# Slices 7, 10, 13, 14 and 15 of the first layer's weights: low parts on VectorE in place of GpSimd

## The chip, the cores and the metric

One NeuronCore of a Trainium2 chip runs the whole program. The metric is device microseconds of one execution, median over the runs. Engines: PE is TensorE, DVE is VectorE, ACT is ScalarE, POOL is GpSimd, SP is the engine whose queue issues the DMAs.

## What is computed

A gated linear attention (batch 4, 8 heads, 768 positions, head size 48) is followed by two feed-forward layers with different activation functions. In the reference, cut to what matters:

```python
for t in range(S):
    state = f[:, :, t, :, None] * state + np.einsum('bhd,bhe->bhde', k[:, :, t], v[:, :, t])
    y[:, :, t] = np.einsum('bhd,bhde->bhe', q[:, :, t], state)
x = y.transpose(0, 2, 1, 3).reshape(3072, 384)
h = x @ w_in                                         # first layer, 384 -> 2048
x = (np.maximum(h, 0) + np.log1p(np.exp(-np.abs(h)))) @ w_out   # 2048 -> 384
h = x @ w_in2                                        # second layer
out = np.where(h >= 1, h, np.where(h <= -1, 0, (h + 1) ** 2 / 4)) @ w_out2
```

All of it is float32. The kernel gets the precision of float32 out of matmuls in a shorter format by splitting each operand into a high part (a rounded copy) and a low part (the original less the high part) and adding three products: high x high, high x low, low x high.

## The kernel before

The 3072 tokens are worked on in 8 groups of 384 (three attention units of 128 tokens each). A layer has 16 slices t of 128 hidden columns. For each group and slice, `up` (9 matmuls into `h_ps`), the activation function on ScalarE and VectorE, and `down` (9 matmuls into `y_ps`) are done; `down(t)` runs one slice after `up(t + 1)`, as the body of each group issues `up(slot)` and then `down(slot - 2)`. The code spells the order of each engine out by hand and ties the engines together with counting semaphores.

Weights come as slices of 128 x 768 numbers (up and down part together), slices 0 to 15 for the first layer, 16 to 31 for the second. `load_w(m)` on SP's queue brings slice m into one of six buffers `w_raw`; before load m + 6 may be issued, slice m must have been split (`slice_split`). `split_w(m)` on ScalarE (L611) writes the high part `w_hi`; `split_w(m)` on VectorE (L819) or on GpSimd (L395) writes the low part `w_lo`. Which of the two does it, is decided by `pool_splits(m)`, and four places ask it: the two `split_w`, and the waits in `slice_split`, which PE's `up` (before it uses a slice) and SP's `load_w` go through. Each of the two engines has a semaphore of its own, `w_done` and `w_done_pool`, and a wait is for the number of slices up to m that this engine has done.

The start of the kernel matters here. `first_group` gives the order in which all engines go through the attention units of group 0 (`prep`, `main`) and the first thirteen slices: each engine takes from this list what is its own. After it, VectorE does `gated(0, 0, 0)` (the activation function's last step, L726, output `gate`) and `split_lo(0, 0)` (L742, output `g_lo`), and then `rest_of_first`: `prep(1, 0, 3)` and the slices 13, 14 and 15. On VectorE `prep(1, 0, 3)` is three instructions (L771, L773, L776), and on GpSimd it is the multiplication of `q` by `inv` (L390). Only after that comes the body of group 0, which on VectorE begins with `gated(0, 0, 1)` and `split_lo(0, 1)`.

PE, in the meantime, has issued `up(0)`, `up(1)`, and then in the body `up(2)`, `down(0)`, `up(3)`, `down(1)`, attention matmuls of group 1 (L471 and L482, `main` step 0), `up(4)`, `down(2)` and so on. `up(n)` waits for `g_done` of slice n - 2, since its bank of `h_ps` must have been read; `down(n)` waits for `glo_done` of slice n.

In the text, `gated(1)`, `g_hi(1)`, `g_lo(1)`, `up(3)` and so on stand for the work on slice t of group 0, layer 0. The part of `g_hi` is done on ScalarE (L599): it waits for `gated(t)` and is waited for by `split_lo(t)`.

Of the kernel before, what the change touches and what calls it, by code (L numbers as in the profile page):

```python
# [16 lines left out]
FT = DF // P  # L17
# [20 lines left out]
def build(nc, qkf, v, w, out, x_mid):  # L38


    with ExitStack() as ctx:
# [213 lines left out]

        def pool_splits(m):

            return m in (1, 4, 7, 10, 13, 14, 15, 2 * FT - 2, 2 * FT - 1)

        def slice_split(eng, m):  # L260

            if pool_splits(m):
                eng.wait_ge(w_done_pool, sum(pool_splits(i) for i in range(m + 1)))
            else:
                eng.wait_ge(w_done, sum(not pool_splits(i) for i in range(m + 1)))
# [694 lines left out]
```

## Time and profile before

| | us |
|---|---|
| runs | 984.65, 984.26, 2411.18 |
| median of the runs | 984.65 |
| the profiled execution's span | 980.0 |

| engine | busy us | share of the span |
|---|---|---|
| PE, matmuls | 950.8 | 97% |
| DVE | 552.1 | 56% |
| ACT | 477.0 | 49% |
| POOL | 87.6 | 9% |

The span runs from the first to the last instruction of the profiled execution; the time of a run holds in addition what lies around it. One of the three runs, 2411.18, stands alone far above the two others. PE is busy nearly all the time, but not in the first 70 us: by the page, the mean granted clock of PE in the second fortieth of the span (24.5 to 49 us) is 0.5, in the first and third 0.9, and from there on 0.9 or more.

### The profile page before, as it was taken

What the parts mean: (1) busy time and instruction counts of PE and PEld (TensorE: products, weight loads), DVE (VectorE), ACT (ScalarE), POOL (GpSimd) and SP (SyncE); (2) the same over time, 40 slices, a digit from 0 to 9 for tenths busy, and PEclk for the clock granted to TensorE, in tenths of its full rate; (3) what the DMA queues carried; (4) which work ended last, traced back from release to release, by engine and by line L of the source; (5) the groups of instructions that cost most, each with busy time, mean ns of one, the idle gap of its engine ahead of it and who ended that gap; (6) DMA issues with size and microseconds to landing.
All of it is one profiled execution on the core that took longest, in us unless ns stands there. A gap on an engine that the chain in (4) does not pass through costs nothing.

```text
span 980.0 us, 16612 instructions
## 1 busy us (share of the span) xinstructions
PE 950.8 (97%) x5912; PEld 933.2 (95%) x5912; DVE 552.1 (56%) x1057; ACT 477.0 (49%) x1001; POOL 87.6 (9%) x71
## 2 busy tenths in 40 slices
PE   6879999999999999999999999999999999999997
PEld 3779999999999999999999999999999999999996
DVE  6875556465556465565644665555555555555553
ACT  3455665565656565656557853333333333333322
POOL 4341102011111011110100010000000000000000
PEclk9599999999999999999999999999999999999999
DMA  8813121211213031212202310101010101010000
GB/s 195 227 29 65 34 58 34 57 36 33 58 40 58 28 66 33 57 33 76 78 2 68 128 65 1 49 2 48 0 48 0 48 0 48 0 49 1 25 1 28
DMA packets 16716, 46.62 MB, mean 48 GB/s; under 512 B 2048, under 2 KB 8192, under 8 KB 16640
## 3 DMA queue, kind: packets, MB, share of 16 engines
q1 hardware_dynamic: 16640, 45.62, 17.8%
q8 instruction: 46, 0.75, 0.3%
q14 instruction: 30, 0.25, 0.1%
HBM read 36.18 MB, written 9.44 MB: 47 GB/s over the span
## 4 chain that ended last, share of the span: by engine, by line
PE 94%; DVE 3%; ACT 1%; issue 1%; DMA 1%; POOL 0%; SPq 0%; DVEq 0%; ACTq 0%; POOLq 0%
PE h_ps L416 14%; PE y_ps L416 13%; PE y_ps L418 13%; PE y_ps L417 13%; PE h_ps L417 13%; PE h_ps L418 13%; PE a_ps L503 4%; PE a_ps L482 2%; PE a_ps L499 2%; PE c_ps L489 1%; PE c_ps L471 1%; PE b_ps L509 1%; DVE dec L761 1%; DVE g_lo L742 1%; DMA v_sb<-v 1%
## 5 line engine op out<-in xcount | busy, mean ns | idle before, releaser
L742 DVE TENSOR_TENSOR g_lo<-gate,g_hi 128x384 fp32r<-128x384 f32 x256 | 162.2, 634 | 344.9 <-ACT g_hi L599 344.9
L416 PE MATMUL h_ps<-x_hi,w_hi 128*128 128x384 f32 x768 | 263.6, 343 | 4.0 <-DVE gate L726 2.6
L417 PE MATMUL h_ps<-x_lo,w_hi 128*128 128x384 f32 x768 | 257.2, 335 | 0.0
L418 PE MATMUL h_ps<-x_hi,w_lo 128*128 128x384 f32 x768 | 257.1, 335 | 0.0
L587 ACT ACTIVATE soft<-h_ps 128x384 f32<-128x384 f32 x128 | 63.0, 492 | 258.6 <-PE h_ps L418 258.5
L416 PEld LDWEIGHTS h_ps<-x_hi,w_hi 128*128 128x128 f32 x768 | 144.5, 188 | 9.0 <-DVE gate L726 3.5
L417 PEld LDWEIGHTS h_ps<-x_lo,w_hi 128*128 128x128 f32 x768 | 144.5, 188 | 0.0
L418 PEld LDWEIGHTS h_ps<-x_hi,w_lo 128*128 128x128 f32 x768 | 144.3, 188 | 0.0
L583 ACT ACTIVATE soft<-h_ps 128x384 f32<-128x384 f32 x128 | 63.0, 492 | 148.7 <-PE h_ps L418 148.5
L599 ACT ACTIVATE g_hi<-gate 128x384 fp32r<-128x384 f32 x256 | 131.8, 515 | 5.8 <-DVE gate L726 3.9
L416 PE MATMUL y_ps<-g_hi,w_hi 128*128 128x384 f32 x384 | 129.0, 336 | 4.8 <-DVE g_lo L742 4.8
L418 PE MATMUL y_ps<-g_hi,w_lo 128*128 128x384 f32 x384 | 129.1, 336 | 0.0
L416 PE MATMUL y_ps<-w_hi,g_hi 128*128 128x384 f32 x384 | 128.5, 335 | 0.4 <-DVE g_lo L742 0.3
L417 PE MATMUL y_ps<-g_lo,w_hi 128*128 128x384 f32 x384 | 128.8, 335 | 0.0
L418 PE MATMUL y_ps<-w_hi,g_lo 128*128 128x384 f32 x384 | 128.3, 334 | 0.0
L417 PE MATMUL y_ps<-w_lo,g_hi 128*128 128x384 f32 x384 | 128.3, 334 | 0.0
L416 PEld LDWEIGHTS y_ps<-g_hi,w_hi 128*128 128x128 f32 x384 | 72.5, 189 | 5.1 <-DVE g_lo L742 5.1
L734 DVE SCALAR_TENSOR_TENSOR gate<-soft,h_ps 128x384 f32<-128x384 f32 x128 | 70.9, 554 | 4.4
L416 PEld LDWEIGHTS y_ps<-w_hi,g_hi 128*128 128x128 f32 x384 | 72.1, 188 | 1.0 <-DVE g_lo L742 1.0
L418 PEld LDWEIGHTS y_ps<-g_hi,w_lo 128*128 128x128 f32 x384 | 72.5, 189 | 0.0
L417 PEld LDWEIGHTS y_ps<-g_lo,w_hi 128*128 128x128 f32 x384 | 72.5, 189 | 0.0
L418 PEld LDWEIGHTS y_ps<-w_hi,g_lo 128*128 128x128 f32 x384 | 72.1, 188 | 0.0
(84 smaller groups left out, 1168.7 us busy)
## 6 DMA issues: line engine op xcount, KB each, us to landing
qkf_sb<-qkf SPq DMA_DIRECT2D x48, 288.0 KB, 4.7
w_raw<-w SPq DMA_DIRECT2D x32, 384.0 KB, 4.6
v_sb<-v SPq DMA_DIRECT2D x24, 192.0 KB, 4.8
x_mid<-y_sb SPq DMA_DIRECT2D x8, 576.0 KB, 3.2
x_in<-x_mid SPq DMA_DIRECT2D x8, 576.0 KB, 4.1
out<-y_sb SPq DMA_DIRECT2D x8, 576.0 KB, 3.3
```

The lines of the kernel that those rows point to most:

```text
L416: nc.tensor.matmul(out_ap, hi1, hi2, start=start, stop=False, skip_group_check=True)
L417: nc.tensor.matmul(out_ap, hi1, lo2, start=False, stop=False, skip_group_check=True)
L418: return nc.tensor.matmul(out_ap, lo1, hi2, start=False, stop=stop, skip_group_check=True)
L471: mm = nc.tensor.transpose(c_ps[:, p * ROWS:(p + 1) * ROWS], k[0:ROWS, p, :], ident[0:ROWS, 0:ROWS])
L482: mm = nc.tensor.matmul(bank[:, p * P:(p + 1) * P], k[a:a + D, p, :], q[a:a + D, p, :], start=True, stop=True, skip_group_check=True)
L499: nc.tensor.matmul(a_ps[:, c], q[0:ROWS, p, :], state[0:ROWS, p, :], start=(p == 0), stop=False, skip_group_check=True)
L503: mm = nc.tensor.matmul(a_ps[:, c], scores[:, a, p, :], v_sb[:, j, c], start=False, stop=True, skip_group_check=True)
L583: nc.scalar.activation(s, h, ACT.Abs).then_inc(abs_done, 1)
L587: nc.scalar.activation(s, h, ACT.Relu, bias=1.0).then_inc(abs_done, 1)
L599: nc.scalar.activation(g_hi[:, t % 2, :], gate[:, t % 2, :], ACT.Copy).then_inc(ghi_done, 1)
L734: nc.vector.scalar_tensor_tensor(out=g, in0=s, scalar=0.25, in1=h, op0=ALU.mult, op1=ALU.max).then_inc(g_done, 1)
L742: nc.vector.tensor_tensor(g_lo[:, t % 2, :], gate[:, t % 2, :], g_hi[:, t % 2, :].bitcast(F32), ALU.subtract).then_inc(glo_done, 1)
```

## The change

In `pool_splits`, the slices 7, 10, 13, 14 and 15 are taken out. GpSimd keeps slices 1 and 4 of the first layer and 30 and 31 of the second; VectorE does the others. Since all four places ask the same function, the counts for which PE and SP wait move with it. The subtraction is the same, and its place in each engine's order is that of `split_w(m)` in `first_group` and `rest_of_first`.

```diff
         def pool_splits(m):
 
-            return m in (1, 4, 7, 10, 13, 14, 15, 2 * FT - 2, 2 * FT - 1)
+            return m in (1, 4, 2 * FT - 2, 2 * FT - 1)
```

## Rows read from the trace of the kernel before

**Rows 1.** Window of the steady stretch: each engine's busy time, granted clock, DMA share.
```profile
core 0: us, PE busy (x) PEld busy (x) DVE busy (x) ACT busy (x) POOL busy (x), PEclk, DMA share, GB/s
70.00:570.00 500.00, 497.12 (x3326) 489.27 (x3325) 278.51 (x559) 308.72 (x646) 53.06 (x39) 1.00 0.21 52
```

**Rows 2.** Timeline of VectorE: start, length, line, operation, count, idle before.
```profile
36.86 0.96 DVE L819 TENSOR_TENSOR w_lo<-w_raw,w_hi 128x768 fp32r<-128x768 f32 x1
...
39.33 2.70 DVE L819 TENSOR_TENSOR w_lo<-w_raw,w_hi 128x768 fp32r<-128x768 f32 x2
41.95 0.54 DVE L812 TENSOR_TENSOR x_lo<-h_ps,x_hi 128x384 fp32r<-128x384 f32 x1
42.42 2.09 DVE L819 TENSOR_TENSOR w_lo<-w_raw,w_hi 128x768 fp32r<-128x768 f32 x1
45.45 0.74 DVE L797 TENSOR_TENSOR state<-c_ps,state 48x192 f32<-48x192 f32 x2 [0.94 <-PE a_ps L503]
...
49.66 2.90 DVE L819 TENSOR_TENSOR w_lo<-w_raw,w_hi 128x768 fp32r<-128x768 f32 x2
...
55.95 0.55 DVE L726 SCALAR_TENSOR_TENSOR gate<-h_ps,soft 128x384 f32<-128x384 f32 x1
57.91 5.22 DVE L742 TENSOR_TENSOR g_lo<-gate,g_hi 128x384 fp32r<-128x384 f32 x1 [1.41 <-ACT g_hi L599]
```

**Rows 3.** Timeline of GpSimd, 36 to 66 us.
```profile
38.52 1.82 POOL L395 TENSOR_TENSOR w_lo<-w_raw,w_hi 128x768 fp32r<-128x768 f32 x1 [6.86 <-ACT w_hi L611]
41.10 2.60 POOL L395 TENSOR_TENSOR w_lo<-w_raw,w_hi 128x768 fp32r<-128x768 f32 x1 [0.76 <-ACT w_hi L611]
49.82 1.92 POOL L387 TENSOR_TENSOR qkf_sb<-qkf_sb,dec 112x512 f32<-112x512 f32 x1 [6.13 <-DVE dec L761]
56.12 1.30 POOL L390 TENSOR_TENSOR qkf_sb<-qkf_sb,inv 112x512 f32<-112x512 f32 x1 [4.37 <-DVE inv L776]
57.36 5.35 POOL L395 TENSOR_TENSOR w_lo<-w_raw,w_hi 128x768 fp32r<-128x768 f32 x3
```

**Rows 4.** Timeline of PE, 56 to 71 us.
```profile
56.29 0.34 PE L418 MATMUL y_ps<-g_hi,w_lo 128*128 128x384 f32 x1
56.56 0.45 PE L416 MATMUL h_ps<-x_hi,w_hi 128*128 128x384 f32 x1
...
63.19 0.69 PE L416 MATMUL y_ps<-g_hi,w_hi 128*128 128x384 f32 x1 [4.79 <-DVE g_lo L742]
...
66.23 0.62 PE L471 MATMUL c_ps<-ident,qkf_sb 112*128 112x112 f32 x4
...
67.87 0.44 PE L416 MATMUL h_ps<-x_hi,w_hi 128*128 128x384 f32 x1
...
69.54 0.33 PE L416 MATMUL y_ps<-g_hi,w_hi 128*128 128x384 f32 x1
...
71.10 0.93 PE L489 MATMUL c_ps<-v_sb,k_tok 128*112 128x96 f32 x8
```

**Rows 5.** Timeline of SP's queue, loads of weight slices, 40 to 47.5 us.
```profile
41.19 1.30 SPq L281 DMA_DIRECT2D w_raw<-w  x3
```

**Rows 6.** Timeline of ScalarE, 54 to 58 us.
```profile
54.24 2.30 ACT L611 ACTIVATE w_hi<-w_raw 128x768 fp32r<-128x768 f32 x3
...
57.37 0.51 ACT L599 ACTIVATE g_hi<-gate 128x384 fp32r<-128x384 f32 x1
```

**Rows 7.** Windows for the granted clock; columns as in group 1.
```profile
17.00:18.80 1.80, 0.03 (x3) 0.01 (x1) 1.69 (x4) 1.77 (x5) 0.82 (x1) 1.00 1.03 401
26.00:29.90 3.90, 0.06 (x1) 0.00 (x0) 3.76 (x8) 1.29 (x3) 1.59 (x3) 0.86 1.00 242
29.90:49.00 19.10, 18.49 (x86) 16.72 (x87) 15.61 (x22) 8.65 (x14) 6.18 (x4) 0.50 0.77 224
58.40:63.20 4.80, 0.01 (x1) 0.01 (x1) 4.80 (x2) 1.31 (x3) 4.32 (x3) 0.97 0.00 2
63.20:66.50 3.30, 3.30 (x12) 3.20 (x13) 3.02 (x8) 0.94 (x2) 1.00 (x1) 0.52 0.00 0
```

## Prediction

> **What bounds the kernel now.** I read the windows by stage first [rows 1]. Between 70 and 570 us the matmul engine (PE) is busy 497.12 of 500.00 us, at a granted clock of 1.00. There PE sets the pace and nothing the change touches runs, but for what is not changed (slices 30 and 31). VectorE has 278.51 busy of 500, so it has room. Whatever the change does must therefore happen in the first 70 us, where PE waits for others, and it reaches the end of the kernel as a plain shift of PE's stream: a microsecond by which `up(0, 0, 4, 0)` starts earlier or later is a microsecond of span.
>
> Next, what PE waits for there. Its timeline [rows 4] has one large wait, 4.79 us, for `g_lo`: `down(0)` issues its last matmul at 56.29, `up(3)` starts at 56.56 and needs 1.67 us (as 67.87 to 69.54), to 58.23, then nothing until `down(1)` at 63.19. The VectorE timeline shows why [rows 2]: `split_lo` (L742) for t=1 starts at 57.91 and takes 5.22 us, where `gate`, of the same size, takes 0.55. The GpSimd timeline [rows 3] shows three slice subtractions in a row, 57.36 to 62.71. VectorE finishes 0.42 us after the last of them, at 63.13. So a VectorE subtraction with both inputs in SBUF does not run beside a GpSimd one; it is held until GpSimd lets go, and GpSimd with a queue of ready work doesn't let go between its instructions.
>
> **Part 1, slices 7 and 10 (39 to 45 us).** Removed: GpSimd's 1.82 us at 38.52 and 2.60 at 41.10 [rows 3] (the second began by waiting for VectorE: its end is 43.70). Added to VectorE: two subtractions of 0.96 us [rows 2]. An instruction starts some 0.08 before the end of the one in front (39.33 + 2.70 = 42.03, the next at 41.95), so each costs 0.88. But the same removal takes away two stalls there: slices 6 and 8 took 2.70 where two free ones take 1.84, and slice 9 took 2.09 where 0.96 is normal. New order from 39.33: slices 6, 7, 8, then `x_lo` (0.47 from 41.95 to 42.42), then 9 and 10: 39.33 + 5 x 0.88 + 0.47 + 0.08 = 44.28. Before, it was 42.42 + 2.09 = 44.51. The next VectorE instruction is released by PE at 45.45, so 1.2 us of slack cover this part: cost nothing. Without that cover each microsecond would delay `x_lo` of the third unit and `up(0)` one for one. SP's queue: load 13 waits for slice 7, load 12 in front of it for slice 6; loads 12, 13 and 14 go from 41.19 on, the last when slice 8 is done at 42.03 [rows 5]. After the change slice 6 is done at 40.29, slice 7 at 41.17, slice 8 at 42.05: no load is later by more than some hundredths. Load 15 is behind them and waits in addition for the third attention unit, whose matmuls PE ends at 45.45. ScalarE takes slices 13 to 15 only at 54.24 [rows 6]. Nothing.
>
> **Part 2, slices 13 to 15 (55.95 to 65 us).** Removed: three subtractions on GpSimd, 5.35 us, and with them the 4.7 us hold on `g_lo`. Added: the three stand in VectorE's stream *ahead* of `gated` for t=1, which started at 55.95 [rows 2]. Their `w_hi` are ready in time (ScalarE 54.24 to 56.54, [rows 6]). Who is delayed: `gated(1)` releases `up(3)` on PE (it waits for `g_done`) and `g_hi(1)` on ScalarE, which releases `g_lo(1)`, which releases `down(1)`. Step by step:
>
> - Slice 13 starts at 55.95. GpSimd's `q` multiplication (L390) becomes ready at 56.12 and wants the same access. The trace has this very pattern at 49.66: two VectorE subtractions of slices queued, a GpSimd multiplication issued 0.16 us after the first started. VectorE took 2.90 for the pair, GpSimd 1.92 instead of 1.3, so GpSimd went in between. A second case: GpSimd's 41.10 went in ahead of slice 9 at 42.42. I take the pair at 2.90: slices 13 and 14 end at 58.85. The bounds: 1.84 if GpSimd doesn't get in, and 0.4 more if it got in ahead of slice 13 (57.42 + 3 x 0.88 + 0.08 = 60.14 for the end of slice 15, against 59.73 below).
> - Slice 15: 58.77 to 59.73. `gated(1)`: 59.65 to 60.20 (0.55). PE starts 0.06 later, as 56.50 to 56.56 before: `up(3)` at 60.26.
> - `g_hi(1)` takes 0.51, the handovers 0.03 each (57.88 to 57.91): 60.23 to 60.74, `g_lo(1)` 60.77 to 61.33. GpSimd is idle by then.
> - PE at full clock [rows 4]: `up(3)` 1.67, ends at 61.93, after `g_lo(1)`. `down(1)` 1.56 (69.54 to 71.10): 63.49. The attention matmuls 1.64 (66.23 to 67.87): `up(4)` starts at 65.13. Before: 67.87. Gain 2.74 us.
>
> So 4.96 us of waiting (58.23 to 63.19) do not all come back: 3.80 us of new waiting (56.46 to 60.26) appear ahead of `up(3)`, which used to run at once. What follows keeps its distance: `gated(2)` needs `soft(2)`, which ScalarE makes right behind `g_hi(1)`, at a like 0.51, so by about 61.3; `gated(2)` is then done at about 61.9, and PE wants it for `up(4)` at 65.1.
>
> **PE's clock takes part of it.** The granted clock of stretches [rows 7]: 26.00 to 29.90, PE idle, mean 0.86, so it fell to half (1.2 GHz) 1.1 us before the end, after 2.8 us idle; 17.00 to 18.80 idle, stayed at 1.00; 58.40 to 63.20, mean 0.97, fell after 4.5 us. The new idle stretch of 3.8 us is longer than the 2.8 after which it fell once, so I expect a fall near 60. After 63.19 PE worked at half until about 66.4 (mean 0.52 over 63.20 to 66.50), 3.2 us. At half clock a matmul of 384 columns takes 0.32 us (nine from 63.19 to 66.23, less the first one's start), at full 0.173 (1.56 / 9), so a microsecond at half loses 0.46. I take the same 3.2 us: 1.47 lost, gain 2.74 - 1.47 = 1.27 us. Bounds: no fall, gain 2.74; the 19 us at half after 29.90, a loss (below).
>
> Here the Trainium skill bears on it (SBUF — State Buffer, "SBUF: two separate sides"): VectorE and GpSimd hold their shared port pair exclusively for a whole instruction, the one that starts first gets it, the other blocks fully. By that rule the multiplication, issued at 56.12, waits for slice 13 and slice 14 for the multiplication: the same 2.90 that the pair at 49.66 took. The page doesn't say who is next when both wait, and there the sum by it would be either 1.27 or that of the third case below. The trace agrees with the exclusive hold: 5.22 us for `g_lo`.
>
> **Sum.** Part 1: 0. Part 2: -1.27. Against the profiled span: 980.0 - 1.27 = 978.7 us. The measured times 984.26 and 984.65 lie 4.26 and 4.65 above the span; with the middle of these, 4.45, the forecast is 983.1 us.
>
> **Rivals.**
> - *The clock doesn't fall.* Gain 2.74: 981.7. For it: 1.8 us idle left it alone and the work of `down(0)` is dense. Against: the fall after 2.8 us.
> - *GpSimd comes last.* Three slices 55.95 + 3 x 0.88 = 58.59, `gated(1)` ends 59.14, `up(3)` at 59.20. `g_lo(1)` is then held by the multiplication (58.67 to 59.93) to 60.35, still before `up(3)` ends. Gain 2.74 + 1.06 = 3.8, or 2.3 with the clock fallen: 980.7 to 982.1. Against: the pair at 49.66. For: three GpSimd instructions in a row shut VectorE out.
> - *It cancels.* The idle stretch has only moved, from behind `up(3)` to ahead of it, and 18 matmuls instead of 9 are behind it when the clock is at half; if it stays at half for about 6 us (2.74 / 0.46), or if it stays for 5 us and the multiplication gets in ahead of slice 13, nothing is left: 984.0 to 984.8.
> - *Slower.* The place is the same: PE resumes at 60.26 at half clock and stays there as it did from 29.90 to 49.00 (mean 0.50 over 19.1 us though it was busy 18.49). Price 19.1 x 0.46 = 8.8, less 2.74: +6.0, 990.7. It decides from 6 us at half onward. Against: that was small attention work; with dense 384-column matmuls the clock came back in 3.2 us.
>
> **Chances.** Forecast 0.56 (982.4 to 983.9), no fall 0.20, GpSimd last 0.08, cancels 0.12, slower 0.04. The range leaves out the slower case and part of the third: 981.3 to 984.8. A difference of 2% is 19.7 us, about what a measurement of this kernel can tell from no change. No case comes near it: within 2% 0.98, the rest split evenly.
>
> **What would show it.** Right: no `g_lo` longer than about 1 us near 60; GpSimd idle after the `q` multiplication at about 58.0; slice 14 on VectorE about 2 us long and 13 and 15 about 0.96; PE waiting some 3.6 us for `gate` ahead of `up(3)` and not for `g_lo`; half clock from about 60 to 63.5; `up(4)` near 66.6; everything up to 55.9 as before, slice 10 done by 44.3; the rest of the kernel with the same distances. Wrong: a PE wait before 55 that wasn't there, a VectorE slice still running when PE releases it at 45.45, or a clock that stays at half beyond 66.

## The result, and the profile after

The changed kernel takes 979.73 us (977.52 to 980.32, 4 runs), the kernel before 984.45 us (982.85 to 984.65, but for the one run of 2411.18): ratio 0.9953, interval 0.9937 to 0.9968. Timed a second time it was 981.54 us (12 runs) against 983.82 (29 runs), ratio 0.997, interval 0.9955 to 0.9985. So the change makes the kernel faster by some 2 to 5 us (the medians differ by 4.7 us the first time and by 2.3 us the second). The forecast was a gain of 1.3 us, a time of 983.1 us, with 981.3 as the lower end. The sign and the place are right; the size is too small.

The page of the changed kernel has nearly the same PE work in a shorter span (engine, busy us, share, instructions):

```profile
span 975.8 us, 16612 instructions
PE 950.2 (97%) x5912; PEld 931.8 (95%) x5912; DVE 548.2 (56%) x1062; ACT 477.8 (49%) x1001; POOL 80.4 (8%) x66
```

Timeline of VectorE after the change, 36 to 68 us; the lines answer to [rows 2]:

```profile
37.62 2.68 DVE L819 TENSOR_TENSOR w_lo<-w_raw,w_hi 128x768 fp32r<-128x768 f32 x3
...
40.69 1.81 DVE L819 TENSOR_TENSOR w_lo<-w_raw,w_hi 128x768 fp32r<-128x768 f32 x2
43.54 0.74 DVE L797 TENSOR_TENSOR state<-c_ps,state 48x192 f32<-48x192 f32 x2 [1.03 <-PE a_ps L503]
...
47.76 2.88 DVE L819 TENSOR_TENSOR w_lo<-w_raw,w_hi 128x768 fp32r<-128x768 f32 x2
...
54.82 2.69 DVE L819 TENSOR_TENSOR w_lo<-w_raw,w_hi 128x768 fp32r<-128x768 f32 x3
57.42 0.55 DVE L726 SCALAR_TENSOR_TENSOR gate<-h_ps,soft 128x384 f32<-128x384 f32 x1
58.56 0.56 DVE L742 TENSOR_TENSOR g_lo<-gate,g_hi 128x384 fp32r<-128x384 f32 x1 [0.59 <-ACT g_hi L599]
```

Timeline of GpSimd, as [rows 3]:

```profile
47.91 1.91 POOL L387 TENSOR_TENSOR qkf_sb<-qkf_sb,dec 112x512 f32<-112x512 f32 x1 [16.08 <-DVE dec L761]
54.98 3.66 POOL L390 TENSOR_TENSOR qkf_sb<-qkf_sb,inv 112x512 f32<-112x512 f32 x1 [5.15 <-DVE inv L776]
```

Timeline of PE, the first matmul of `down(0)`, `up(3)`, `down(1)`, the attention matmuls and `up(4)`, as [rows 4]:

```profile
53.53 0.41 PE L416 MATMUL y_ps<-g_hi,w_hi 128*128 128x384 f32 x1
...
58.03 0.44 PE L416 MATMUL h_ps<-x_hi,w_hi 128*128 128x384 f32 x1 [2.70 <-DVE gate L726]
...
59.72 0.33 PE L416 MATMUL y_ps<-g_hi,w_hi 128*128 128x384 f32 x1
...
61.28 0.55 PE L471 MATMUL c_ps<-ident,qkf_sb 112*128 112x112 f32 x4
...
62.85 0.44 PE L416 MATMUL h_ps<-x_hi,w_hi 128*128 128x384 f32 x1
```

`g_lo` of t=1 takes 0.56 us where it took 5.22. PE waits 2.70 us for `gate` in place of 4.79 for `g_lo`. The three slices take 2.69 us together, 0.87 for each step, and the `q` multiplication on GpSimd, ready at 54.98, is 3.66 us long: since it needs 1.3 us by itself ([rows 3]), it was held until VectorE's row of three had ended at 57.51. The pair at 47.76 went the other way, 2.88 us with GpSimd in between, as at 49.66 in [rows 2].

For what follows I use one distance: from the start of `down(0)` to the start of `up(4)` on PE. What the moved slices 13 to 15 do to PE lies in it: behind `up(4)` the next slice, `up(5)`, starts 6.63 us later in the kernel before and 6.65 us later here. In the kernel before, `down(0)` starts with this line:

```profile
54.91 0.33 PE L416 MATMUL y_ps<-g_hi,w_hi 128*128 128x384 f32 x1
```

With `up(4)` at 67.87 ([rows 4]) the distance is 67.87 - 54.91 = 12.96 us. Here it is 62.85 - 53.53 = 9.32. The rest of the difference between the two profiles lies elsewhere: `down(0)` itself starts 1.38 us earlier, and no instruction that the change moved explains that. The experiments under "The clock, and executions of the same kernel" go after it.

### The profile page after: what moved, and what is told of

It is laid out like the page before. It is cut to its first block, busy times and chain, and to the rows that moved or that the text cites. A ratio compares the mean times of both kernels' runs of the same rounds, so it can differ in the third digit from the quotient of the medians.

```text
span 975.8 us, 16612 instructions
## 1 busy us (share of the span) xinstructions
PE 950.2 (97%) x5912; PEld 931.8 (95%) x5912; DVE 548.2 (56%) x1062; ACT 477.8 (49%) x1001; POOL 80.4 (8%) x66
## 4 chain that ended last, share of the span: by engine, by line
PE 95%; DVE 2%; ACT 1%; issue 1%; DMA 1%; POOL 0%; SPq 0%; DVEq 0%; POOLq 0%
PE h_ps L416 14%; PE h_ps L417 14%; PE h_ps L418 14%; PE y_ps L416 13%; PE y_ps L418 13%; PE y_ps L417 13%; PE a_ps L503 4%; PE a_ps L499 2%; PE a_ps L482 2%; PE c_ps L489 2%; PE c_ps L471 1%; PE b_ps L509 1%; DMA v_sb<-v 1%; DVE dec L761 0%; PE y_ps L456 0%
## 5 line engine op out<-in xcount | busy, mean ns | idle before, releaser
L742 DVE TENSOR_TENSOR g_lo<-gate,g_hi 128x384 fp32r<-128x384 f32 x256 | 157.5, 615 | 344.7 <-ACT g_hi L599 344.7
```

The lines of the kernel that those rows point to most:

```text
L742: nc.vector.tensor_tensor(g_lo[:, t % 2, :], gate[:, t % 2, :], g_hi[:, t % 2, :].bitcast(F32), ALU.subtract).then_inc(glo_done, 1)
```

## The experiments

**Which slices carry the gain.** First the changed kernel again, then each part of the change alone. The edit is the list in `pool_splits`; a slice that is put back into it stays on GpSimd. In `only_13_15` slices 13 to 15 alone are moved to VectorE, in `only_7_10` slices 7 and 10 alone (the comments name the runs).

```diff
-            return m in (1, 4, 2 * FT - 2, 2 * FT - 1)
+            return m in (1, 4, 7, 10, 2 * FT - 2, 2 * FT - 1)         # only_13_15
+            return m in (1, 4, 13, 14, 15, 2 * FT - 2, 2 * FT - 1)    # only_7_10
```

> The changed kernel as it is, timed once more beside the kernel before. Theory A (VectorE keeps the shared access through its three queued slices, so gate of t=1 ends 3 us after the q multiplication became ready, and the remaining difference between single profiles is where the clock's half spells fall): ratio 0.995 to 0.997, L390 on GpSimd again about 3.6 us long, VectorE's three slices about 2.7 us together, up(4) 3.4 to 3.9 us after the place it had relative to down(0) in the kernel before. Theory B (who goes first is a coin toss at every execution): the multiplication goes in between here, the three slices take about 3.9 us, and the gain falls to 2.7 us or less.

> Slices 13, 14 and 15 on VectorE, slices 7 and 10 stay on GpSimd. If all of the gain comes from the hold that the three GpSimd subtractions put on g_lo, this has the whole gain of the change (3.5 to 5 us, ratio 0.995 to 0.9965). If slices 7 and 10 carry a part, as the profile of the changed kernel suggests at first sight (its up(0) starts 1.9 us earlier), the gain here is 1 to 2 us smaller.

> Slices 7 and 10 on VectorE, slices 13 to 15 stay on GpSimd. If part 1 is covered by PE's attention work, the ratio is 1.000 within 0.001, with g_lo of t=1 again about 5.2 us long. If the 1.9 us by which up(0) was earlier in the profile of the changed kernel belong to these two slices, the ratio is 0.998.

Measured: slices 13 to 15 alone 980.66 us, ratio 0.9972 (0.9958 to 0.9986), slices 7 and 10 alone 982.9 us, ratio 0.9994 (0.998 to 1.0008), the whole change 0.997 (0.9955 to 0.9985). PE's timeline with slices 13 to 15 alone, `down(0)`, `up(3)`, `down(1)`, `up(4)`:

```profile
53.54 0.33 PE L416 MATMUL y_ps<-g_hi,w_hi 128*128 128x384 f32 x1
...
57.89 0.45 PE L416 MATMUL h_ps<-x_hi,w_hi 128*128 128x384 f32 x1 [2.63 <-DVE gate L726]
...
59.57 0.33 PE L416 MATMUL y_ps<-g_hi,w_hi 128*128 128x384 f32 x1
...
62.70 0.45 PE L416 MATMUL h_ps<-x_hi,w_hi 128*128 128x384 f32 x1
```

The distance is 9.16 us, that of the whole change. PE's timeline with slices 7 and 10 alone still has the wait:

```profile
56.38 0.33 PE L416 MATMUL y_ps<-g_hi,w_hi 128*128 128x384 f32 x1
...
64.66 0.56 PE L416 MATMUL y_ps<-g_hi,w_hi 128*128 128x384 f32 x1 [4.79 <-DVE g_lo L742]
...
69.47 0.44 PE L416 MATMUL h_ps<-x_hi,w_hi 128*128 128x384 f32 x1
```

Its distance is 13.09. So the gain belongs to slices 13 to 15: alone they have that of the whole change, in the timing (0.9972 and 0.997) and in the distance. Both ratios are a smaller gain than the 0.995 to 0.9965 expected for slices 13 to 15, and the second profile of the changed kernel missed too: it gained 2.3 us in the distance (12.96 - 10.64) where 3.4 to 3.9 was expected, for a reason that the clock gives below. Slices 7 and 10 are free as far as the timing can tell; its interval reaches from 2.0 us gained to 0.8 us lost. Theory B of the first run, a coin toss at every execution, falls: in all five profiles with the three slices on VectorE in a row (the changed kernel four times, the last two under the clock below, and slices 13 to 15 alone) they take 2.69 us and L390 3.65 to 3.67.

**One slice, two slices.** What stays on GpSimd is put back one by one.

```diff
-            return m in (1, 4, 2 * FT - 2, 2 * FT - 1)
+            return m in (1, 4, 15, 2 * FT - 2, 2 * FT - 1)        # keep_15
+            return m in (1, 4, 14, 15, 2 * FT - 2, 2 * FT - 1)    # keep_14_15
```

> Slice 15 stays on GpSimd, the rest as in the change. Counted from the start of slice 13 on VectorE. Theory A (each engine keeps the shared access while its own next instruction is already queued): VectorE's pair takes 1.82 us, GpSimd's L390 is about 2.8 us long, slice 15 on GpSimd runs from 3.1 to 4.9 us and holds g_lo of t=1 to 5.3; down(1) at 5.4 us (changed kernel 4.9, kernel before 7.2). Theory C (a VectorE pair is always split, only a triple is not): the pair takes 2.9 us, as slices 11 and 12 do, L390 1.9 us. Time between the changed kernel and the kernel before, ratio 0.996 to 0.999.

> Slices 14 and 15 stay on GpSimd. From the start of slice 13 on VectorE: slice 13 takes 0.95 us, L390 ends at 2.2, the two GpSimd slices at 5.8, g_lo of t=1 at 6.25 and down(1) starts at 6.3 us (kernel before 7.2). Each slice that stays on GpSimd behind the multiplication adds 1.8 us to the hold on g_lo, each that moves adds 0.87 ahead of gate. Ratio 0.998 to 1.000.

With slice 15 on GpSimd, timeline of VectorE:

```profile
56.05 1.82 DVE L819 TENSOR_TENSOR w_lo<-w_raw,w_hi 128x768 fp32r<-128x768 f32 x2
57.78 0.55 DVE L726 SCALAR_TENSOR_TENSOR gate<-h_ps,soft 128x384 f32<-128x384 f32 x1
58.93 2.29 DVE L742 TENSOR_TENSOR g_lo<-gate,g_hi 128x384 fp32r<-128x384 f32 x1 [0.59 <-ACT g_hi L599]
```

and of GpSimd, where L390 waits for the pair and slice 15 follows it at once:

```profile
56.21 2.80 POOL L390 TENSOR_TENSOR qkf_sb<-qkf_sb,inv 112x512 f32<-112x512 f32 x1 [4.37 <-DVE inv L776]
58.96 1.84 POOL L395 TENSOR_TENSOR w_lo<-w_raw,w_hi 128x768 fp32r<-128x768 f32 x1
```

From the start of slice 13, `down(1)` starts at 5.22 us here (61.27 - 56.05) and at 6.12 (60.01 - 53.89) with slices 14 and 15 on GpSimd, where `g_lo` is held for 4.06 us; expected were 5.4 and 6.3, and the changed kernel has 4.90 in its first profile. Theory A's working holds within 0.2 us; theory C (a pair is always split) falls, the pair took 1.82. Ratios 0.9955 (0.9939 to 0.9972) and 0.9973 (0.9948 to 0.9999). The intervals of these two, of the whole change and of slices 13 to 15 alone overlap, so the timing doesn't rank them. Both came out faster than expected: the first lies just below its 0.996 to 0.999, the second just below its 0.998 to 1.000. PE's distance ranks the first behind the change, as expected: 9.53 us (64.51 - 54.98) against 9.2 and 9.3 with the clock at full. For the second it is 11.98 us (64.82 - 52.84), with the clock fallen in it (mean 0.65 from 60.0 to 64.9).

**What decides who goes next.** Behind the scans (L761) GpSimd gets in after VectorE's first subtraction, behind L776 it doesn't. First the number of slices behind the scans is raised from two to three, and that behind L776 lowered to two:

```diff
             split_w(12)
+            split_w(13)
             prep(1, 0, 2)
...
-            for m in range(13, FT):
+            for m in range(14, FT):
```

> Slice 13 moved up on all engines to stand right behind slice 12: three VectorE slices behind the scans, two behind the inv instruction. Theory C (a triple is not split): the three behind the scans take 2.7 us and L387 on GpSimd 3.6 us. Theory D (what stands in front decides: behind a scan GpSimd gets in after the first slice, behind L776 it does not): the three take 3.8 us with L387 1.9 us long, and the pair of slices 14 and 15 takes 1.8 us with L390 2.8 us long. Time as the changed kernel within 1 us: 0.87 us less in front of up(3), 0.3 to 0.9 us more in front of gate of t=0.

Then a scan is put in front of slice 13. It adds 0.42 us of work whose result nobody reads, and it is now the instruction that releases GpSimd's L390:

```diff
+        scratch = sb("scratch", [P, P])
...
-                    nc.vector.scalar_tensor_tensor(out=f, in0=d, scalar=2.0, in1=f, op0=ALU.add,
-                                                   op1=ALU.mult).then_inc(inv_done, 1)
+                    mm = nc.vector.scalar_tensor_tensor(out=f, in0=d, scalar=2.0, in1=f, op0=ALU.add,
+                                                        op1=ALU.mult)
+                    if isinstance(u, int) and u == 3:
+                        mm = nc.vector.tensor_tensor_scan(scratch[0:ROWS, :], cap[0:ROWS, :], cap[0:ROWS, :], 1.0,
+                                                          ALU.mult, ALU.min)
+                    mm.then_inc(inv_done, 1)
```

> The changed kernel with one more scan (of constants, into a tile that nobody reads) between L776 and slice 13 on VectorE; it is the scan that releases GpSimd's L390. Theory D: now GpSimd gets in after slice 13, the three slices take 3.9 us and L390 1.9 us. If the multiplication itself (L390 against L387) or the number of slices decides, nothing changes: three slices 2.7 us, L390 3.6 us.

Three behind the scans, two behind L776, timeline of VectorE (line numbers are one higher):

```profile
51.74 3.76 DVE L820 TENSOR_TENSOR w_lo<-w_raw,w_hi 128x768 fp32r<-128x768 f32 x3
...
58.56 1.82 DVE L820 TENSOR_TENSOR w_lo<-w_raw,w_hi 128x768 fp32r<-128x768 f32 x2
```

and of GpSimd in the same profile, the two multiplications:

```profile
51.90 1.91 POOL L388 TENSOR_TENSOR qkf_sb<-qkf_sb,dec 112x512 f32<-112x512 f32 x1 [17.63 <-DVE dec L762]
58.72 2.79 POOL L391 TENSOR_TENSOR qkf_sb<-qkf_sb,inv 112x512 f32<-112x512 f32 x1 [4.91 <-DVE inv L777]
```

A scan in front of slice 13, timeline of VectorE:

```profile
54.65 0.42 DVE L780 TENSOR_TENSOR_SCAN scratch<-cap 112x128 f32<-112x128 f32 x1
54.98 3.74 DVE L824 TENSOR_TENSOR w_lo<-w_raw,w_hi 128x768 fp32r<-128x768 f32 x3
```

and of GpSimd:

```profile
55.15 1.89 POOL L391 TENSOR_TENSOR qkf_sb<-qkf_sb,inv 112x512 f32<-112x512 f32 x1 [5.39 <-DVE scratch L780]
```

Theory D is borne out in both directions. The same three slices and the same multiplication, ready 0.16 to 0.17 us after slice 13 starts in each case, go 2.69 and 3.66 without the scan and 3.74 and 1.89 with it. Neither the number of slices nor the multiplication decides, but the instruction in front of the first subtraction. That instruction is in every case also the one that releases GpSimd; no run separates the two roles, and what in the hardware makes it so stays open. The version with the scan ran once, so its time has no verdict; PE waited 4.07 us for `gate` in it.

With slice 13 moved up, the ratio is 0.9973 (0.9962 to 0.9984), no better than the change. PE's waits, ahead of `up(2)` and ahead of `up(3)`:

```profile
56.02 0.44 PE L417 MATMUL h_ps<-x_hi,w_hi 128*128 128x384 f32 x1 [1.85 <-DVE gate L727]
...
60.90 0.45 PE L417 MATMUL h_ps<-x_hi,w_hi 128*128 128x384 f32 x1 [1.46 <-DVE gate L727]
```

The second is 1.46 us where the changed kernel has 2.5 to 2.7, and the first is 1.85 where it has 0.6 to 1.2: the wait has in large part moved.

**The clock, and executions of the same kernel.** Two more profiles of each kernel:

> The changed kernel, one more profile. The order of who gets the shared access is fixed (three VectorE slices 2.7 us, L390 3.6 us); the clock is not: in the waiting ahead of up(3), 2.6 us, it stayed at full in one profile of this kernel and fell in another. From down(0) to up(4): 9.3 us if it stays, 10.7 if it falls.

> As the look before it. A forecast in which the clock falls every time would have 10.7 us from down(0) to up(4) here too; a forecast in which it never falls 9.3.

> The kernel before, one more profile. Its wait for g_lo is 4.8 us, so the clock falls every time, in it or within 1.5 us after it: from down(0) to up(4) 13.0 us within 0.4, g_lo of t=1 5.2 us long, slices 11 and 12 again 2.9 us with L387 in between.

> As the look before it. If the place of the clock's half spells differs between executions of one and the same kernel, up(0) starts at a different time here than in the other profiles of this kernel by 1 to 3 us, with no change of the code.

The distance from `down(0)` to `up(4)`, by PE's timelines:

| kernel | profile | `up(0)` starts | `down(0)` to `up(4)` |
|---|---|---|---|
| changed | first | 46.24 | 9.32 |
| changed | second | 48.12 | 10.64 |
| changed | third | 49.68 | 10.65 |
| changed | fourth | 50.09 | 10.63 |
| slices 13 to 15 alone | | 46.23 | 9.16 |
| before | first | 48.15 | 12.96 |
| before | second | 46.95 | 13.85 |
| before | third | 46.83 | 13.87 |
| slices 7 and 10 alone | | 49.62 | 13.09 |

In the second profile of the changed kernel the granted clock was at full through the wait ahead of `up(3)`, fell to half (1.2 GHz) about 0.3 us after `up(3)` had started at 59.14, and rose again near 62.9 (windows; columns as in [rows 1]; the two times follow from the mean of a window that holds the step):

```profile
55.00:59.10 4.10, 1.58 (x10) 1.26 (x8) 4.05 (x6) 2.40 (x5) 3.01 (x1) 1.00 0.01 4
59.10:61.00 1.90, 1.86 (x7) 1.86 (x8) 1.33 (x3) 1.46 (x3) 0.65 (x1) 0.59 0.02 4
61.00:63.50 2.50, 2.50 (x11) 2.50 (x10) 1.41 (x5) 1.29 (x3) 0.89 (x1) 0.63 0.00 0
```

while in the first it stayed at full (2.4 GHz) through the same wait:

```profile
49.60:66.00 16.40, 13.13 (x83) 12.07 (x83) 11.72 (x21) 11.57 (x23) 5.48 (x3) 1.00 0.13 34
```

It fell in three of the five profiles of the changed kernel and of slices 13 to 15 alone, and each time it cost 1.3 to 1.5 us. The second and third profile of the kernel before missed my expectation of 13.0 within 0.4: they have 13.9. The clock was at half there not only through `down(1)` but through most of the attention matmuls behind it, which took 2.35 us (65.64 to 67.99) instead of 1.64; the other 0.2 us stand ahead of `up(3)`. Windows of the second profile, `down(1)` and the attention matmuls:

```profile
62.60:65.60 3.00, 3.00 (x9) 2.95 (x10) 2.88 (x8) 0.94 (x2) 0.68 (x1) 0.50 0.00 0
65.60:68.00 2.40, 2.40 (x22) 1.96 (x20) 0.16 (x1) 0.54 (x1) 0.82 (x1) 0.64 0.00 0
```

And `up(0)` starts anywhere from 46.24 to 50.09 us in profiles of one and the same changed kernel. PE's clock at the start goes with it. In the first profile it was still at full from 30.0 to 32.5 us, in the fourth it was at half from 30 to 44:

```profile
30.00:32.50 2.50, 2.40 (x22) 2.40 (x22) 2.50 (x2) 0.00 (x0) 1.83 (x2) 1.00 0.75 286
```

```profile
30.00:44.00 14.00, 14.00 (x76) 13.50 (x75) 11.70 (x17) 7.44 (x12) 3.34 (x2) 0.50 0.78 231
```

The 1.38 us ahead of `down(0)` in the first pair of profiles lie within such differences: with slices 7 and 10 alone `up(0)` came at 49.62, later than in any profile of the kernel before. The two go together, too: in the two profiles in which the clock stayed at full behind `down(0)`, `up(0)` started at 46.2, in the three in which it fell, at 48.1 or later. So the first profile of the changed kernel, span 975.8 us, shows it at its best; the three others have 979.4 to 980.3, against 980.0 to 980.7 for the kernel before.

**A version that is faster than both.** Slices 13 to 15 stay on GpSimd, but each waits for one `g_lo` more, so that none stands ahead of the `g_lo` that PE needs first:

```diff
-            return m in (1, 4, 2 * FT - 2, 2 * FT - 1)
+            return m in (1, 4, 13, 14, 15, 2 * FT - 2, 2 * FT - 1)
...
-                rest_of_first(prep, split_w)
+                prep(1, 0, 3)
+                for m in range(13, FT):
+                    pool.wait_ge(glo_done, m - 11)
+                    split_w(m)
```

> Slices 7 and 10 on VectorE; slices 13 to 15 stay on GpSimd, but each waits for one more g_lo (of t=1, 2, 3) before it starts, so it stands behind the g_lo that it used to hold and ahead of none that PE is short of. Theory A: both idle stretches of PE shrink: gate of t=1 starts where VectorE's three slices stood (no 2.6 us in front of up(3)), and g_lo of t=1 is normal; down(1) comes about 2.2 us earlier than in the changed kernel, gain over the kernel before 6 to 7 us, ratio 0.993 to 0.994. Rival: the GpSimd subtractions now hold VectorE's scans and the gain over the changed kernel is lost again, ratio 0.995 or more.

It takes 976.53 us against 983.82, ratio 0.9931 (0.9916 to 0.9947). PE's timeline, `down(0)`, `up(3)`, `down(1)`, `up(4)` (line numbers three higher):

```profile
57.13 0.33 PE L419 MATMUL y_ps<-g_hi,w_hi 128*128 128x384 f32 x1
...
58.78 0.44 PE L419 MATMUL h_ps<-x_hi,w_hi 128*128 128x384 f32 x1
...
60.75 0.45 PE L419 MATMUL y_ps<-g_hi,w_hi 128*128 128x384 f32 x1
...
64.00 0.44 PE L419 MATMUL h_ps<-x_hi,w_hi 128*128 128x384 f32 x1
```

VectorE's timeline, `g_lo` of t=1 and what follows it:

```profile
60.13 0.56 DVE L745 TENSOR_TENSOR g_lo<-gate,g_hi 128x384 fp32r<-128x384 f32 x1 [1.41 <-ACT g_hi L602]
...
61.08 1.82 DVE L759 TENSOR_SCALAR inv<-inv 112x512 f32<-112x512 f32 x1
63.03 1.37 DVE L764 TENSOR_TENSOR_SCAN dec<-inv,cap 112x128 f32<-112x128 f32 x4
```

GpSimd's, slices 13 and 14:

```profile
60.77 1.85 POOL L395 TENSOR_TENSOR w_lo<-w_raw,w_hi 128x768 fp32r<-128x768 f32 x1 [1.14 <-DVE g_lo L745]
64.93 1.84 POOL L395 TENSOR_TENSOR w_lo<-w_raw,w_hi 128x768 fp32r<-128x768 f32 x1 [2.31 <-DVE g_lo L745]
```

The distance is 6.87 us: PE has neither of the two long waits, and `down(1)` starts 3.6 us after `down(0)` (60.75 - 57.13), in the first profile of the changed kernel 6.2. A hold is still there (L759, 1.82 us; the same instruction took 0.41 at 63.52 in the kernel before), but PE has no long wait behind it. The rival, that the holds on the scans take the gain back, is out.

## Why the prediction was wrong, point by point

1. *What bounds the kernel, and part 1.* Right in the result. Slices 7 and 10 show no cost and no gain (0.9994, interval 0.998 to 1.0008). Five slices and `x_lo` took from 37.62 to 42.50 on VectorE, 4.88 us; the working had 4.95. The slack to the next VectorE instruction was 1.03. But that slack isn't in every execution. In the second and third profile of the kernel before, PE's attention matmuls ran at full clock from about 40 us on, VectorE came out of its slices only at 44.8, and PE waited for it ahead of `up(0)`:

```profile
46.95 0.66 PE L416 MATMUL h_ps<-x_hi,w_hi 128*128 128x384 f32 x1 [1.90 <-DVE x_lo L812]
```

   There the slices are free for the other reason of the working: with them on VectorE its row is about as long (4.95 us) as it was with the holds of GpSimd (5.18, 39.33 to 44.51).

2. *Who goes first at 55.95.* This is the step that failed. I took the pair at 49.66 as "this very pattern" and let the multiplication in after slice 13. VectorE kept the access through all three. The rival "GpSimd comes last" is what happened, with its numbers: `gated(1)` ends 3.15 us after slice 13 starts (57.42 + 0.55 - 54.82; working: 59.14 - 55.95 = 3.19). That rival had a chance of 0.08. The pattern differed in the one instruction in front, a scan against L776, and nothing in the trace of the kernel before showed that this matters, though its GpSimd row of three slices did show that an engine with queued work can keep the access. The second case that I gave, GpSimd's 41.10 going in ahead of slice 9, was none: VectorE's pair ended at 42.03, and between it and slice 9 stood `x_lo` (41.95 to 42.42, an input in PSUM), which took its normal 0.54 us beside GpSimd, so no subtraction of VectorE was waiting when GpSimd went in. One case each way was a reason for even chances, not for 0.08. The step is worth 1.06 us. It accounts for the error of the distance in three profiles of the changed kernel: the forecast's own distance, clock fallen, is 66.60 - 54.91 = 11.69 us, less 1.06 it is 10.63, and they have 10.63 to 10.65. One step in that rival was still off: I had the multiplication hold `g_lo`, 1.3 us behind the third slice; here L390 ended at 58.64 and `g_lo` started at 58.56 and took its normal 0.56. It cost nothing either way, since PE was still in `up(3)`.

3. *The clock.* The mechanism is right, the certainty wasn't. It fell in three of five profiles. With the fall the gain in the distance is 12.96 - 10.64 = 2.3 us, without it 12.96 - 9.32 = 3.6; the rival's working said 2.3 and 3.8. Against the other two profiles of the kernel before (13.9) it is 3.2 and 4.5. I had also counted the clock's loss in the kernel before as fixed; the distance varied by 0.9 us there.

4. *From the span to the time.* I added 4.45 us, the difference between the two ordinary runs and the span of the profile. In the runs since, the time and the span of one and the same execution lie 1.7 to 2.8 us apart (977.52 and 975.8; 982.88 and 980.7; 981.42 and 978.6), and in those of the kernel before 2.0 to 2.2. So the profiled execution, 980.0, was a quick one of about 982.1 us (an estimate from those differences), and the 984.65 and 984.26 were others. The kernel before spreads from 981.75 to 986.89 in 29 runs. The term did no harm to the forecast, which it only ties to the measured level: 984.45 less the forecast gain of 1.27 is 983.2. Measured median against median, the gain is 2.3 us (second timing) to 4.7 us (first). One sum among the rivals is off without effect: the slower case adds its 6.0 us to 984.65 and not to 984.45.

The first timing has 4.7 us, at the upper end of what the distance gives (2.3 to 4.5) or just above it, from four runs of each kernel; the second has 2.3 us as difference of medians and 3.0 as ratio. That the first came out so high may be luck of the executions; nothing here shows another cause. Both intervals contain 3.2 to 4.4 us. Whether the mean gain is 3 or 4 us isn't settled; 1.3, whose ratio is 0.9987, lies outside both, just outside the second. The range missed for this reason too: the rival that came true gives 980.7 at its lower end, and the range stopped at 981.3.

## What to carry to other kernels

When two engines share an access, work out the order for both winners and price both, unless the instruction in front is the same too. Work of an engine off the path can be moved in time, behind the result that the bounding engine waits for, as well as to another engine. Price both: here moving it to VectorE cost 2.6 us of new waiting ahead of `up(3)`, and delaying it on GpSimd cost PE no long wait. And before a forecast of a few microseconds, ask how far one execution of the same kernel lies from the next: `up(0)` moved by up to 3.9 us here, with the clock at half for a longer or shorter part of the start.

## What I hadn't expected of the hardware

- Behind a scan on VectorE, GpSimd gets the access after VectorE's first subtraction (pair 2.88 to 2.90 us, three 3.74 and 3.76); behind L776 VectorE keeps it (pair 1.82, three 2.69). It was so in every profile that has the case.
- A one-input VectorE instruction was held too: L759, an addition of a constant from SBUF to SBUF, took 1.82 us beside GpSimd's slice, 61.08 to 62.90, with GpSimd done at 62.62. The Trainium skill (SBUF — State Buffer, "Who interferes with whom") says that `tensor_scalar` can run in a mode that uses the shared pair; the trace agrees. `gate`, which reads one input from PSUM, took its 0.55 us beside GpSimd's held L390 at 57.42 in the changed kernel and beside its slice 13 (0.55 at 60.61) in the last version.
- With nearly the same wait of 2.5 to 2.7 us on PE, the granted clock fell to half soon behind it in three executions and stayed at full in two.
